# Dense experts: a group's deferred third block product moves from behind the next group's seventh block product to directly behind its first

**Profiler page.** How to read it: one execution, slowest core, us unless ns; L and a number is a source line. 1 busy time by engine, 2 the same in 40 slices (tenths; PEclk the granted TensorE clock), 3 DMA queues, 4 the chain that set the end, 5 groups by cost and what they waited for, 6 DMA issues and landing times.

```text
span 1333.3 us, 31280 instructions
## 1 busy us (share of the span) xinstructions
PE 1288.8 (97%) x12075; PEld 1010.0 (76%) x12075; DVE 951.2 (71%) x1540; ACT 762.4 (57%) x1429; POOL 710.2 (53%) x859
## 2 busy tenths in 40 slices
PE   7999999999999999999999999999999999998997
PEld 3766767785478888888888888888888886556675
DVE  6999999666666777676677676767655654568984
ACT  6999999763255554555455455555534474226672
POOL 4666687633546767767675776777544500121211
PEclk9999999999999999999999999999999999999999
DMA  7454541012444341433434233323400122467940
GB/s 180 123 134 104 129 111 48 1 49 71 123 171 143 104 147 57 145 99 119 144 103 159 74 113 111 99 82 88 159 1 17 59 101 80 178 207 268 348 177 21
DMA packets 128740, 154.83 MB, mean 116 GB/s; under 512 B 9296, under 2 KB 88696, under 8 KB 128608
## 3 DMA queue, kind: packets, MB, share of 16 engines
q1 hardware_dynamic: 126144, 149.63, 36.5%
q0 software_dynamic: 2240, 3.35, 0.7%
q10 hardware_dynamic: 224, 0.02, 0.0%
HBM read 115.59 MB, written 39.36 MB: 116 GB/s over the span
## 4 chain that ended last, share of the span: by engine, by line
PE 70%; DVE 10%; ACT 9%; POOL 6%; issue 3%; DMA 1%; ACTq 0%; SPq 0%; POOLq 0%; DVEq 0%
PE ps L2130 8%; PE ps L2131 7%; PE ps L2132 7%; PE ps L2071 6%; PE ps L2073 6%; PE ps L2072 6%; PE ps L1972 5%; PE ps L2047 5%; PE ps L2050 5%; PE ps L2051 5%; DVE h_ring L1556 3%; PE ps L1960 2%; POOL parts L868 2%; PE ps L1962 2%; ACT parts L1107 2%
## 5 line engine op out<-in xcount | busy, mean ns | idle before, releaser
L2071 PE MATMUL ps<-x,w 128*128 128x256 f16 x1344 | 366.5, 273 | 8.0 <-ACT parts L1137 4.3
L2073 PE MATMUL ps<-x,w 128*128 128x256 f16 x1344 | 366.3, 273 | 0.0
L2072 PE MATMUL ps<-x,w 128*128 128x256 f16 x1344 | 366.3, 273 | 0.0
L2130 PE MATMUL ps<-w_seven,h_ring 128*128 128x256 f16 x1008 | 275.1, 273 | 7.4 <-DVE h_ring L1556 6.8
L2132 PE MATMUL ps<-w_seven,h_ring 128*128 128x256 f16 x1008 | 274.8, 273 | 0.0
L2131 PE MATMUL ps<-w_seven,h_ring 128*128 128x256 f16 x1008 | 274.8, 273 | 0.0
L2071 PEld LDWEIGHTS ps<-x,w 128*128 128x128 f16 x1344 | 131.2, 98 | 40.9 <-issue 12.0
L2073 PEld LDWEIGHTS ps<-x,w 128*128 128x128 f16 x1344 | 131.4, 98 | 15.3
L2072 PEld LDWEIGHTS ps<-x,w 128*128 128x128 f16 x1344 | 131.4, 98 | 14.3
L863 POOL TENSOR_TENSOR parts<-parts 128x256 f32<-128x256 f32 x72 | 62.6, 870 | 137.7 <-ACT parts L1116 137.7
L2130 PEld LDWEIGHTS ps<-w_seven,h_ring 128*128 128x128 f16 x1008 | 98.5, 98 | 27.3 <-DVE h_ring L1556 12.0
(11 more groups left out here) (265 smaller groups left out, 3182.1 us busy)
## 6 DMA issues: line engine op xcount, KB each, us to landing
w_ready<-w_out SPq DMA_DIRECT2D x48, 448.0 KB, 4.5
w_seven<-w_ready SPq DMA_DIRECT2D x42, 512.0 KB, 5.1
w_parts<-w1a SPq DMA_DIRECT2D x128, 128.0 KB, 2.7
w_parts<-w2a SPq DMA_DIRECT2D x48, 256.0 KB, 2.9
w_in<-w1b SPq DMA_DIRECT2D x4, 2048.0 KB, 9.8
w_in<-w2b SPq DMA_DIRECT2D x4, 2048.0 KB, 9.7
w_in_b<-w1b SPq DMA_DIRECT2D x4, 2048.0 KB, 10.6
w_in_b<-w2b SPq DMA_DIRECT2D x4, 2048.0 KB, 10.3
```

The lines of the kernel that those rows point to most:

```text
L2071: pe.matmul(acc, w_hi, x_hi, start=(opens and kt == 0), stop=False, skip_group_check=not opens)
L2072: pe.matmul(acc, w_hi, x_lo, start=False, stop=False, skip_group_check=not opens)
L2073: last = pe.matmul(acc, w_lo, x_hi, start=False, stop=(kt == 1), skip_group_check=not opens)
L2130: pe.matmul(acc[:, p, :], a_hi, b_hi, start=begins, stop=False, skip_group_check=True)
```

**Starting point.**

- time, median of 3 runs: 1336.66 us (1336.52 to 1339.96)
- the profiled execution's span, first to last instruction: 1333.3 us
- TensorE matmuls busy: 1288.8 us (97%)
- VectorE busy: 951.2 us (71%)
- ScalarE busy: 762.4 us (57%)
- GpSimd busy: 710.2 us (53%)
- TensorE in the chain that ended last: 70% of the span
- granted TensorE clock, mean: 0.995 of full speed

**Computes.**

```python
    for e in range(E):                      # E = 8, D = 512, F = 1024
        h = np.maximum(x @ w1[e], 0.0)
        ye = h @ w2[e]
        out += P[:, e:e + 1] * ye
```

**Patch.** In `group`, the call of `pending` (product 3 of the group before, or of the batched second product before) moves ahead of the wait for `c21_ready` and product 7. `seven`, which already calls `pending` directly behind its product 1, is as it was, and so are the other engines' programs.

```diff
@@ group(g, pending)
                 elif g < GE and i == 0:
                     pe.wait_ge(x_sums_lo, 2 * (g // FQ) + 2)
+                if pending is not None:
+                    pending()
                 reached(pe, c21_ready, g)
                 f_product(g, 7, True)
-                if pending is not None:
-                    pending()
                 pe.wait_ge(b_seeded, g + 1)
                 f_product(g, 6)
                 f_product(g, 2)
```

**Estimate beforehand.** The prediction took TensorE, 97% busy, to set the pace where the change acts. Some 2 us between groups, about 5 behind batched products and 3 from ScalarE's slip made 10 us in all: 1346 us, range 1337 to 1356.

**Effect.** The kernel now needs 2.5% more time.

The changed kernel takes 1370.48 us (median of 4 runs, 1369.39 to 1371.51), the kernel before 1336.64 us beside it: a ratio of 1.0246 (95% interval 1.0229 to 1.0263), 33.8 us slower. The prediction had the direction right, but forecast 9 us (1346 us).

What follows compares the result with a forecast made beforehand.

Steps and rivals of the forecast that it cites:

- the slip of ScalarE's following work: After product 7's copy, up to 0.65 us later, down to freeing bank 0: 0.1 us in 30 groups, 3 us.
- The waits at the moved product 3 itself, behind the batched products: TensorE waits for the wider seed copy: 13 joins x 0.15 us plus 5 late ones x 0.65, about 5 us.
- Between groups: At 76 joins the seed copy is just in time: 0 to 0.06 us lost at each, some 2 us.
- The way to no slower: Joins hold; stalls behind batched products only replace later ScalarE and VectorE waits, leaving 1337 us; within 0.3% had chance 0.21.

**Why the direction was right and the size wrong.**

**The main cause.** The change cost 33.8 us (1336.64 to 1370.48 us). Most of that comes because a group's product 7 now ends later, while ScalarE's program has work of 0.9 to 1.7 us, the preparation of coming weights, queued behind its copy of product 7. ScalarE idles for product 7 and only then does the preparation. So its copy of product 6, for which TensorE's product 5 waits, and VectorE's sum for C21 (one quarter of the group's result), for which the next group's product 7 waits, both come late. With that preparation put ahead of the copy, and TensorE's order as changed, the kernel took 1349.53 us, 21.0 us less; the same edit to the kernel before changed nothing (ratio 0.9999).

**Where it happens.** Above all behind the 18 batched second products (`seven`). With only their product 3 moved ahead of product 7 the kernel was 26.6 us slower; with only the 76 moves between two groups it was 11.5 us slower. In the group behind a batched product, and the next, TensorE's losses, added up from the starts of its matmuls, grew from 1.9 to 26.8 us. Late copies of product 6 in the first of these groups, and late sums for C21 in the second, appear behind the ten batched products that have the 1.7 us preparation behind them, and behind none of the other eight.

**The step that failed.** The prediction said that product 7 ends 0.65 us later, and sized the slip of ScalarE's following work by that: 0.1 us in each of 30 groups, 3 us in all. 0.65 us is right for a product of a group, 6 matmuls. The deferred batched product is 24 matmuls, 2.6 us; the prediction named it, and priced the wait for the copy that seeds its bank, but not its length. In the place read from the trace, ScalarE then waited 3.10 us to copy product 7 (in the kernel before, 0.29). With only 6 of those 24 matmuls put ahead of product 7 the kernel was 7.0 us slower, not 26.6, while the wait for the seed copies hardly changed (6.4 and 7.1 us): the length makes the difference.

**What stood behind the copy was not followed.** The prediction followed ScalarE to the copy that frees bank 0 (L1137), and there its total was near: 12.8 to 16.4 us lost in front of product 1, 3.6 more against 3 forecast. It did not look at the copy of product 6 (L1121), for which product 5 waits: there TensorE's loss went from 5.6 to 17.7 us. Nor did it follow the second step, from ScalarE's preparation to VectorE, whose own half (2.0 us) waits for it and stands ahead of the sum that frees bank 1: the loss in front of product 7 went from 3.1 to 12.7 us. These two are 21.7 of the 34.6 us that TensorE lost more.

The Trainium skill, "PSUM — Partial Sum Buffer", section "Engine vs sequencer instructions", says that the queues of ScalarE, VectorE and GpSimd are strict first in, first out. The trace of the changed kernel agrees: behind one batched product, the preparation's input was ready by about 578.7 us (GpSimd's last step began at 577.95 and took 0.73 us), and ScalarE, idle, began the preparation only at 581.17, behind the copy of product 7 that stood ahead of it (580.89).

**What was right.** The waits at the moved product 3 itself, behind the batched products. There the loss grew by 5.7 us against 5 forecast: 0.18 us at each of thirteen joins where the seed copy was on time (0.13 to 0.15 forecast), and 0.72 to 0.78 us at five where ScalarE was late (0.65 more than before forecast). The prediction read 0.2 us lost before at each of these five; the view that it read counts such a wait twice, and it was 0.1. Between groups the size was near, 3.5 us against 2 forecast, but for another reason: the loss was not spread thin over 76 joins, it fell on nine. At seven of these ScalarE began the seed copy straight behind 1.06 to 1.08 us of weight preparation (L1063), and TensorE lost 0.46 or 0.48 us; at two it came from another copy (0.06 and 0.12). At the other 67 the copy was just in time and nothing was lost.

**The way to no slower** that the prediction gave was that these stalls would only replace later waits of the same groups. They did not: TensorE's losses grew by 34.6 us, the whole difference.

**What stays open.** With the preparation ahead of the copy 12.8 us are left. TensorE's gaps show 9.2 us of added loss at the two kinds of moved product and 5.6 in front of products 1 and 5, less some 1.5 in front of products 6 and 7. The loss in front of products 1 and 5 belongs to the moves between groups: outside the two groups behind a batched product it was 17.7 us in the kernel before, 17.9 with the 18 batched ones alone moved and 25.0 with the 76 alone. That the 0.65 us slip of product 7 carries it there is argued from the order, and no run took it apart.

**What to carry to other kernels.**

When work is moved within one engine's order, price its whole length against everything it now stands ahead of, and check that length separately for each thing a deferred call can be: here the same call was 6 matmuls in one place and 24 in another. Then follow the delayed result into the engine that consumes it, and on to the next engine, in program order: what an in-order engine has queued behind that wait, needed or not, slips with it, and the first wait that slips need not be the dearest, as here. A preparation that depends on nothing late belongs ahead of a wait that has become long; where the wait was short, the same move gained nothing here.

**What the runs showed of the hardware.**

The handover times were steady. Where it was free, ScalarE's copy began 0.31 us after the start of the last matmul that it waited for (609.96 to 610.27 in the kernel before), and TensorE's waiting matmul 0.05 to 0.06 us after the end of the copy (in the changed kernel one copy ended at 617.39 + 0.58 = 617.97, the matmul began at 618.02). With copies of 0.37 us (256 columns) and 0.58 us (512), a copy from bank to bank takes 0.73 and 0.94 us in all, from the start of the last matmul to the start of the next that needs it. One product of six matmuls in between covers 0.76 us (7 x 0.109). So the narrow copy just fits, and the wide one lost 0.18 us in the changed kernel at each of the thirteen joins where ScalarE was free.
